# Seven block products for the second product of a mixture, with weight sums prepared during attention

### What is the reference?

```python
def reference(...):
    # 1. attention: a local band of 96 keys and 8 global keys, bias by distance
    scores = q @ k.T / sqrt(D) + bias;  scores = where(keep, scores, -1e9)
    x = softmax(scores) @ v                       # -> (1536, 512)
    # 2. first mixture: 8 experts, each token goes to its best one
    y[mask] = gate_w[mask] * (relu(xc[mask] @ w1[e]) @ w2[e]);  x = x + y
    # 3. second mixture: 4 experts, every token goes through all of them
    p = domain_probs / (domain_probs.sum(-1) + 1e-9)
    for e in range(4):                            # w1: 512 x 1024, w2: 1024 x 512
        h = relu(x @ w1[e])
        out += p[:, e:e+1] * (h @ w2[e])
```

### What was edited?

The second product of units 1 to 7 becomes seven block products too, 126 matmuls of 256 columns in a step, in three kinds of accumulation (`SECOND`, `SLOT`, `BLOCK`). Its left operand needs sums of hidden blocks, made by VectorE from `c11`, `c21`, `c22`; GpSimd makes six of the seven low parts, ScalarE the high parts. VectorE reads 21 results of 256 columns into `X` in a step where it read 6 of 512. The weights' block sums (13 tasks, four subtractions of 128 x 512 each) are made by GpSimd in attention from 1 MB loads and stored to DRAM (`tw_d`, 1 MB each); the second mixture loads them. The first unit stays as it was. `raw0` is put at another address, and one weight piece is loaded after attention's blocks.

```diff
 # SyncE, attention
+            def block_sums(n):
+                if n:
+                    sp.wait_ge(t_made, min(8 * n, SUMS))
+                    for i in range(2 * n - 2, min(2 * n, TASKS)):
+                        sp.dma_start(tw_d[i], stage_t[i % 2].rearrange("p a k d -> p (a k d)")).then_inc(t_st[i % 2], 16)
+                for i in range(2 * n, min(2 * n + 2, TASKS)):
+                    u = i // 2 + 1 + i % 2
+                    rows = m2w1_rows if i % 2 else m2w2_rows
+                    sp.dma_start(stage_raw[i % 2], rows[u // 2][u % 2]).then_inc(raw2_ld if i % 2 else raw1_ld, 16)
...
                         sp.wait_ge(o_done, 2 * n)
                         store_x((n - 1) // 2, (n - 1) % 2)
+                    block_sums(n)
+                for j in range(2):
+                    sp.wait_ge(t_st[j], LOADS[j])
+                load_piece(7)
 # GpSimd, attention
+            def block_sums(i):
...
+                pool.wait_ge(raw2_ld if i % 2 else raw1_ld, 16 * (i // 2 + 1))
+                wait(pool, t_st[i % 2], 16 * (i // 2))
+                pool.tensor_tensor(made[:, 0, :, :], a12, a11, ALU.subtract).then_inc(t_made, 1)
+                if i % 2:
+                    pool.tensor_tensor(made[:, 2, :, :], a22, a12, ALU.subtract).then_inc(t_made, 1)
+                    t2 = 1
+                else:
+                    pool.tensor_tensor(made[:, 1, :, :], a12, a22, ALU.subtract).then_inc(t_made, 1)
+                    t2 = 2
+                pool.wait_ge(t_made, 4 * i + 1)
+                pool.tensor_tensor(made[:, t2, :, :], a22, made[:, 0, :, :], ALU.subtract).then_inc(t_made, 1)
+                pool.wait_ge(t_made, 4 * i + 3)
+                pool.tensor_tensor(made[:, 3, :, :], a21, made[:, t2, :, :], ALU.subtract).then_inc(t_made, 1)
...
                 for n in range(1, NB):
+                    block_sums(2 * n - 2)
                     pool.wait_ge(k_lo, 2 * n + 2)
                     windows(n, 1, NI)
                     globals_(n)
+                    block_sums(2 * n - 1)
 # GpSimd, second mixture
+            def low_part(n, name, from_):
+                j = SLOT[name]
+                pool.wait_ge(hd_hi, hi_count(0, 1, n, name))
+                pool.tensor_tensor(slot_lo[j][:, :, :], from_, slot_hi[j][:, :, :].bitcast(F32), ALU.subtract).then_inc(pool_lo, 1)
...
+                low_part(n, "P1", c11)
+                low_part(n, "P7", slot_f[2])
+                pool.wait_ge(s_new, sums(0, 1, n, 4))
+                low_part(n, "P6", slot_f[3])
+                low_part(n, "P5", c21)
+                low_part(n, "P4", c22)
+                low_part(n, "P3", c11)
 # TensorE, second mixture
+            def later_outputs(m, half, b, second):
+                start = second and not b
+                for name in SECOND:
+                    slot, blk_ = SLOT[name], BLOCK[name]
+                    fresh = name in ("P1", "P7")
+                    for k in range(3):
...
+                        for x, (hp, wp) in enumerate(((0, 0), (0, 1), (1, 0))):
...
+                            h_ = slot_lo[slot] if hp else slot_hi[slot]
+                            for c in range(2):
+                                w_ = w2h[:, blk_, c, :] if not wp else w2l[:, blk_, c, :] if blk_ < 3 else t2l[:, blk_ - 3, c, :]
+                                mm = pe.matmul(out_, h_[:, c, k * P:(k + 1) * P], w_,
+                                               start=(fresh and x == 0 and c == 0), stop=(x == 2 and c == 1), skip_group_check=not fresh)
+                        mm.then_inc(m2y, 1)
 # VectorE, second mixture, 21 times in a step
+                    dve.scalar_tensor_tensor(X[:, t, d0:d0 + 256], ps[:, bank, c0:c0 + 256], p_, X[:, t, d0:d0 + 256],
+                                             ALU.mult, ALU.add).then_inc(acc_done, 1)
```

More of the change, by code:

```diff
@@ L354, in build @@
         raw1, raw2 = raw0[:, 0:4, :], raw0[:, 4:8, :]
+        w2h = over_at("w2h", [P, 7, 2, 256], F32R, SHARED_AT + 4 * 15360)
+        w2l = over_at("w2l", [P, 3, 2, 256], F32R, SHARED_AT + 4 * 18944)
+        t2l = over_at("t2l", [P, 4, 2, 256], F32R, RAW_AT + 4 * 2048)
+        t2f = at(raw0[:, :, :].rearrange("p a b -> p (a b)"), 2048, (4, 2, 256), "")
+        SLOT_AT = [AREA_AT, AREA_AT + 4 * 1536, AREA_AT + 4 * 3072, SHARED_AT + 4 * TMP_AT]
+        slot_hi = [over_at(f"slot_hi{j}", [P, 2, HT], F32R, SLOT_AT[j]) for j in range(4)]
+        slot_lo = [over_at(f"slot_lo{j}", [P, 2, HT], F32R, SLOT_AT[j] + 4 * 768) for j in range(4)]
+        slot_f = [None] + [at(area, 1536 * j + 768, (2, HT), "") for j in (1, 2)] + [at(shared, TMP_AT + 768, (2, HT), "")]
+        c11 = at(shared, TMP_AT + 1536, (2, HT), "")
+        c21 = at(shared, TMP_AT + 2304, (2, HT), "")
+        c22 = slot_f[1]
+        stage_raw = [at(shared, 14336 + 2048 * j, (4, 512), "") for j in range(2)]
+        stage_t = [at(shared, 18432, (4, 2, 256), ""), at(ringf, 14336, (4, 2, 256), "")]
         ps = ctx.enter_context(nc.psum_tensor("ps", [P, 8, 512], F32))
@@ L477, in build @@
         out_st = sem("out_st")
+        t_st = [sem(f"t_st{j}") for j in range(2)]
+        relus = sem("relus")
+        s_new = sem("s_new")
+        pool_lo = sem("pool_lo")
         block = ctx.enter_context(nc.Block())
@@ L518, in build, with by_new, by_next, hi_count @@
         LOCAL = (3, 4, 5, 0, 1, 2)
+        NEXT = ("P1", "P2", "P6", "P7", "P5", "P4", "P3")
+        SECOND = ("P1", "P7", "P6", "P2", "P5", "P4", "P3")
+        SLOT = {"P1": 0, "P7": 2, "P6": 3, "P2": 0, "P5": 2, "P4": 1, "P3": 3}
+        BLOCK = {"P1": 0, "P2": 1, "P3": 2, "P5": 3, "P7": 4, "P6": 5, "P4": 6}
+        HIGH = {"P1": 1, "P4": 2, "P7": 3, "P6": 4, "P2": 5, "P5": 6, "P3": 7}
+        LOW = {"P1": 1, "P7": 2, "P6": 3, "P5": 4, "P4": 5, "P3": 6}
+        FIRST_PART = {"P1": 1, "P2": 1, "P3": 2, "P6": 3, "P5": 3, "P7": 4, "P4": 4}
+        SECOND_PART = {"P7": 1, "P5": 1, "P6": 2, "P4": 2, "P1": 3, "P2": 3, "P3": 4}
+        TASKS = 2 * (NU - 1) - 1
+        SUMS = 4 * TASKS
+        LOADS = (16 * ((TASKS + 1) // 2), 16 * (TASKS // 2))
+        SUM_BANK = (2, 6, 7)
+        SIDE_BANK = (3, 4, 5)
+        def by_new(m, half, b, each, k):
+            return m * (4 * each) + ((2 * half + b - 2) * each + k)
+        def by_next(m, half, each, k):
+            return m * (2 * each) + ((half - 1) * each + k)
+        def hi_count(m, half, b, name):
+            return by_new(m, half, b, 7, 16 + HIGH[name])
+        def lo_count(m, half, b, name):
+            return by_new(m, half, b, 6, LOW[name])
+        def sums(m, half, b, k):
+            return by_new(m, half, b, 5, k)
+        def multiplied(m, half, b, k):
+            return by_new(m, half, b, 21, NT + k)
+        def taken(m, half, b, k):
+            return by_new(m, half, b, 21, NT + k)
+        def first_part(m, half, k):
+            return m * 8 + (half - 2) * 4 + 8 + k
+        def second_part(m, half, k):
+            return by_next(m, half, 4, 2 + k)
         def token_tile(b, k):
@@ L682, in _ @@
                         load_piece(2 * n - 6)
[L683 removed]
+                        if n < 6:
+                            load_piece(2 * n - 5)
                     if n:
@@ L692, in _ @@
             with sp.Else():
+                for n in range(NB):
+                    block_sums(n)
+                for j in range(2):
+                    sp.wait_ge(t_st[j], LOADS[j])
                 with sp.Fori(0, NI) as i:
@@ L820, in _ @@
                     globals_(n)
+                    block_sums(2 * n - 1)
             with pool.Else():
-                pool.nop()
+                for i in range(TASKS):
+                    block_sums(i)
             def gather_x(e):
@@ L1154, in step, with second_high @@
                     hidden(ps[:, 3 * f, 0:HT], 2 + f, 0)
[L1156 to L1174, removed]
+            def second_high(m, half, j):
+                if j < 2:
+                    act.wait_ge(raw2_ld, by_next(m, half, 32, LOADS[1] + 32))
+                    act.activation(w2h[:, 3 + 2 * j:5 + 2 * j, :, :].rearrange("p a k d -> p (a k d)"),
+                                   t2f[:, 2 * j:2 * j + 2, :, :].rearrange("p a k d -> p (a k d)"), ACT.Copy).then_inc(w2_hi, 1)
+                elif j == 2:
+                    act.wait_ge(raw1_ld, by_next(m, half, 32, LOADS[0] + 48))
+                    act.activation(w2h[:, 0:2, :, :].rearrange("p a k d -> p (a k) d"), raw1[:, :, 0:256], ACT.Copy).then_inc(w2_hi, 1)
+                else:
+                    act.activation(w2h[:, 2, :, :], raw1[:, 2:4, 256:512], ACT.Copy).then_inc(w2_hi, 1)
@@ new lines, in later_step @@
+            def later_step(m, half, b, last):
+                more = b and not last
+                for f in range(2):
+                    wait(act, pool_lo, by_new(m, half, b, 6, 0))
+                    act.wait_ge(prod, by_step(m, half, b, 14, 1 + f))
+                    act.activation(c11[:, f, :], ps[:, f, 0:HT], ACT.Copy).then_inc(copied, 1)
```

(238 more changed lines are left out.)

93 lines of the change are left out of this document (74 added, 19 removed).

### What did one profiled run look like?

The page is one execution under the profiler, slowest core; times in us unless marked ns, Lnnn a source line. Parts: engine busy times, 40 slices in busy tenths (PEclk is TensorE's granted clock), DMA queues, the critical chain, the costliest instruction groups (busy, mean ns, idle before and its releaser), DMA issues.

```text
span 746.8 us, 11269 instructions
## 1 busy us (share of the span) xinstructions
PE 735.7 (99%) x4182; PEld 648.2 (87%) x4182; DVE 462.6 (62%) x923; ACT 325.8 (44%) x586; POOL 88.0 (12%) x123
## 2 busy tenths in 40 slices
PE   8999999999999999999999999999999999999996
PEld 4999997688888889989899898998989989889895
DVE  6776776999999876544743752654574275365342
ACT  4666655589888534214221340431432234143130
POOL 4101000217246500000000000000000000000203
PEclk9999999999999999999999999999999999999999
DMA  9879951599996110300110020030011012000102
GB/s 157 171 182 274 255 167 44 210 386 380 372 303 121 49 44 1 113 0 1 57 57 0 10 105 1 1 112 0 0 60 53 0 32 81 0 1 0 56 28 84
DMA packets 85970, 74.12 MB, mean 99 GB/s; under 512 B 52642, under 2 KB 58788, under 8 KB 85924
## 3 DMA queue, kind: packets, MB, share of 16 engines
q1 hardware_dynamic: 81924, 64.97, 28.6%
q0 software_dynamic: 3456, 8.43, 4.2%
q10 hardware_dynamic: 544, 0.13, 0.1%
HBM read 67.19 MB, written 6.33 MB: 98 GB/s over the span
## 4 chain that ended last, share of the span: by engine, by line
PE 95%; DVE 2%; issue 1%; ACT 1%; DMA 0%; POOLq 0%; POOL 0%; DVEq 0%; SPq 0%
PE ps L2210 34%; PE ps L2176 31%; PE ps L2070 12%; PE ps L1869 3%; PE ps L1878 3%; PE ps L1894 3%; PE ps L1893 2%; PE ps L1843 2%; PE ps L1912 1%; PE ps L2043 1%; PE ps L1902 1%; DMA nn_i<-in_n_local 0%; PE ps L2037 0%; PE ps L2197 0%; PE ps L2119 0%
## 5 line engine op out<-in xcount | busy, mean ns | idle before, releaser
L2176 PE MATMUL ps<-xs,w1s 128*128 128x384 f32 x1344 | 237.1, 335 | 0.4 <-DVE xs_f L1711 0.4
L2176 PEld LDWEIGHTS ps<-xs,w1s 128*128 128x128 f32 x1344 | 233.7, 188 | 2.7 <-DVE xs_f L1711 0.7
L2210 PE MATMUL ps<-w2s,h_hi 128*128 128x512 f32 x760 | 234.5, 390 | 0.0
L2210 PEld LDWEIGHTS ps<-w2s,h_hi 128*128 128x128 f32 x760 | 142.2, 188 | 28.9
L2210 PE MATMUL ps<-w2s,h_lo 128*128 128x512 f32 x380 | 148.2, 390 | 0.0
L1760 DVE SCALAR_TENSOR_TENSOR X<-ps,prn,X 128x512 f32<-128x512 f32 x84 | 63.0, 750 | 121.8 <-PE ps L2210 121.3
L1122 ACT ACTIVATE shared<-ps 128x384 f32<-128x384 f32 x94 | 45.2, 488 | 183.3 <-PE ps L2176 183.3
L1728 DVE TENSOR_TENSOR shared<-ps,shared 128x384 f32<-128x384 f32 x96 | 52.2, 556 | 91.4 <-ACT shared L1122 68.1
L2210 PEld LDWEIGHTS ps<-w2s,h_lo 128*128 128x128 f32 x380 | 71.3, 188 | 14.9
L903 POOL DMA_INDIRECT out<-X,dst_i x12 | 11.6, 968 | 477.7 <-DVE X L1760 477.7
L1125 ACT ACTIVATE h_hi<-shared 128x384 fp32r<-128x384 f32 x96 | 49.7, 525 | 36.2 <-DVE shared L1728 36.2
(11 more groups left out here) (200 smaller groups left out, 846.9 us busy)
## 6 DMA issues: line engine op xcount, KB each, us to landing
ring<-in_moe_w SPq DMA_DIRECT2D x24, 1024.0 KB, 15.6
raw<-in_moe_w SPq DMA_DIRECT2D x16, 1024.0 KB, 5.0
shared<-in_moe_w SPq DMA_DIRECT2D x8, 1024.0 KB, 15.1
X<-in_v SPq DMA_DIRECT2D x16, 192.0 KB, 2.8
ys_d<-X SPq DMA_DIRECT2D x8, 384.0 KB, 3.3
X<-in_k SPq DMA_DIRECT2D x14, 192.0 KB, 4.1
shared<-in_q SPq DMA_DIRECT2D x14, 192.0 KB, 4.3
X<-in_v SPq DMA_DIRECT2D x16, 96.0 KB, 2.7
```

The lines of the kernel that those rows point to most:

```text
L2176: mm = pe.matmul(out_, w1s[:, wp, WI[name], c, f * P:(f + 1) * P], xs[:, 3 * b:3 * b + 3, xp, XI[name], c, :], start=(not onto and x == 0 ...
L2210: mm = pe.matmul(ps[:, 6 + k % 2, :], h_, w2s[:, wp, c, :], start=(x == 0 and c == 0), stop=(x == 2 and c == 3))
```

### What were the times without the change?

| what | value |
|---|---|
| three executions | 747.62, 747.97, 749.15 us |
| the profiled execution: span | 746.8 us |
| TensorE matmul busy | 735.7 us (99%), clock granted in full in nearly all slices |
| VectorE, ScalarE, GpSimd busy | 462.6, 325.8, 88.0 us |
| the chain that ended last | TensorE 95%: `outputs` 34%, `products` 31%, first mixture 12% |
| DMA share and rate, 30 to 45 us (attention, no weight pieces) | 0.62, 135 GB/s |
| DMA share and rate, 75 to 90 us (attention, with weight pieces) | 1.00, 269 GB/s |
| DMA share and rate, 165 to 180 us (first mixture, weights only) | 1.05, 383 GB/s |
| a 1 MB weight load in the second mixture, issue to landing | 5.0 us (median of 16) |

### Faster or slower?

Run time went up by 14.0%.

After the change the kernel takes 853.8 us (median of 4; 850.8 to 856.1) against 748.14 us before it on the same chip: a ratio of 1.140, 95% interval 1.138 to 1.143. That is 106 us slower, where 39 us slower was forecast, and outside the range of 762 to 804 us.

What follows compares the result with a forecast made beforehand. The prediction took TensorE to bound the kernel almost everywhere. It added 52 us lost in attention to 748 us and took off 13 us gained in the second mixture: 787 us, range 762 to 804.

Steps and rivals of the forecast that it cites:

- this mechanism: Attention: key copies wait inside a round of sums, stores and loads, 8 us more per block six times; 52 us taken.
- The step that failed: Attention: the next pair of loads is issued once both sums are done, behind two 1 MB stores; round about 22.5 us.
- The other terms: Attention round: two stores of 1 MB 5.5 us, then 5.0 us until the load lands; a block sum 5.2 us.
- The first round: Attention: some 6 us for the first round, besides 8 us more for each of six blocks.
- DMA traffic: Attention: 26 MB more is about 69 us of full traffic, said to point the same way as the round.
- GpSimd's subtractions: Attention: a subtraction of 512 elements takes 1.31 us, so a block sum of four is 5.2 us.
- The forecast sum: Attention: two block sums with 1.8 us of copies, 12.3 us, then stores and landing; a round of about 22.5 us.
- the step: Second mixture: 126 matmuls of 256 columns at about 0.12 us make 15.3 us, saving about 1.1 us a step.
- the gain: Second mixture: 14 changed steps save about 15 us, less 2 us for waits; 13 us gained.
- GpSimd's low parts: Second mixture: they must arrive in time; with VectorE's more, smaller reads, 2 us taken off for waits.

### Why was the prediction wrong?

**The main cause, and what the prediction had of it.** The weights' block sums that GpSimd makes in attention made every block wait for a serial round (load, sum, copies of the key windows, store, next load) of 28.3 us, where blocks had followed each other every 14.5 us; that moved the start of the first mixture from 139.7 to 246.8 us, 107 us, and is the whole loss. With the sums, their loads and their stores left out it starts at 139.9 us and the kernel takes 745.9 us. The prediction named this mechanism (key copies behind a sum, the sum behind a load, the load behind both former sums) and laid 52 us to it. The direction was right and the size half.

**The step that failed: when the loads are issued.** The prediction let the loads and the stores ahead of them follow the second sum, 5.2 us after the copies, and summed a round to 22.5 us (its terms make 22.8). SyncE works through its program in order, and ahead of the stores and loads stood the loads of `v` and the store of `x` for the block before. Those wait for that block's last products, and in TensorE's order the last products stand behind the first tiles of the new block, which wait for the very copies that the round holds up. So 11.0 us, not 5.2, passed between the copies and the load, 9.2 of them ahead of the store of `x`. With only the sums' transfers put ahead of those waits in SyncE's order, the mean round fell to 24.0 us, single rounds to 22.25 us, and the kernel from 853.8 to 822.7 us. The other terms held: a landing of 10.0 us behind the stores (10.5 forecast), a sum of 5.1 us (5.2).

**The first round was mis-sized too.** Some 6 us were put down for it; the second block's copies ended at 35.9 us in place of 19.7, 16.2 us later. The first load was issued at 21.25 us, behind the opening loads of `q`, `k` and `v`, and its sum began at 29.24 us. In all: 16.2 us for the first round, 87.7 for six rounds (169.6 us against 81.9), 3.2 behind the last copies, 107.1 us. The prediction counted 14.5 us for each of the six intervals before; the first had been 9.5 us, which is 5.0 us more of the miss.

**DMA traffic was no second proof.** The prediction saw 26 MB as 69 us of full traffic that "points the same way". The mean DMA share in attention was 0.75, as before (0.74). With the sums' transfers cut to 32 KB each the kernel still took 793.1 us: 60.7 us came back, as each round waits for a landing, and 45 us of loss stayed with hardly any bytes. With all bytes in place and only GpSimd's copies put ahead of the first sum it fell to 807.3 us. There the DMA share reached 1.08 to 1.12 from 75 to 120 us, so traffic can be the next limit, and TensorE still waited 22.9 us for copies. How the 61 us that this kernel still lay above the one without sums divide between these and SyncE's order stays open.

**GpSimd's subtractions were of the forecast size and mattered by half.** A subtraction took 1.26 to 1.28 us, where 1.31 was forecast. With subtractions of 16 elements the round fell by 3.4 us and the kernel to 829 us: only the sum ahead of the copies is in the chain. The forecast sum had both in it, and that happened to make up for a part of SyncE's wait that it lacked.

**The clock added a part that was not forecast.** After each wait for the copies, 10.0 us on average, TensorE went on at the lower of its two levels, 1.2 GHz: the granted clock was 0.50 from 63.9 to 69.0 us, behind a wait of 9.5 us. Its mean is 0.72 from 20 to 225 us, where it was 1.00 from 20 to 125 us, and six small logit matmuls took 1.28 us in place of 0.73. The Trainium skill, in "TensorE: Matmul & The Clock Gate", section "Loop structure matters more than you think", shows a loop with a DMA wait ahead of each matmul as the bad form, because TensorE runs cold in it. The trace agrees: the clock is 0.50 in the 5 us behind each of the waits that end at 63.9, 91.7 and 119.5 us. As the logit matmuls stand in the chain between copies and loads, the slow clock lengthened the round itself: TensorE's rows there take 6.9 us, and at the full clock, by the starts of the logit rows (0.59 us in place of 1.13), they would take about 3.6, an estimate. No run tests this by itself.

**The second mixture: the step was right, the gain was not.** 256-column matmuls were taken to be 0.12 us and measured 0.120; a step fell by 1.27 us (1.1 forecast). Fourteen steps at the new pace would have given 18.0 us (415.9 us against 433.9); only 5.0 arrived, where 13 were forecast. GpSimd's low parts, for which 2 us had been taken off, held TensorE up once, for 0.4 us. Nearly all the rest went at the second and third turn of TensorE's loop over experts: 6.7 us of idle time, with the clock at 0.77 and 0.89 in the 15 us from each turn's start. In the kernel without sums, the same loop written out took the time from 745.9 to 733.3 us and the changed units from 427.3 to 415.9 us with no idle time. The loop before the change had 624 matmuls in a turn and no wait; the new one has 840. What TensorE waits for there is not named by the profile; that it comes with the jump back is shown by the loop written out; whether it is the fetching of instructions no run shows.

**The end** became 2.5 us longer, from the last matmul to the last store, which the prediction left out.

### What carries over to other kernels?

Before work is put into an engine's free time, follow its waits all the way round through every engine's program order, the one that issues the DMAs above all: an issue that stands behind a wait for the previous block can close a loop through an engine that the work never touches. Free time of 12.8 us in a block was there on GpSimd; what was not there was a place in its order where waiting for a load held nobody up. The Trainium skill, in "Perfetto Trace Analysis", section "DMA Optimizations", says that, above all with loops or control flow, it may make sense to give the inputs to one engine that can issue DMAs and the outputs to another; no run here tries that.

### What was not expected of the hardware?

- A loop's turn can cost TensorE time: two stretches of 1.3 to 2.0 us each at the start of a turn of 840 matmuls and as many weight loads, none in a turn of 624; with the lower clock behind them 11.4 us in two turns (427.3 us against 415.9 with the loop written out).
- Behind the last long wait in attention TensorE stayed at its lower level for some 30 us, though its matmul rows lie back to back there (15.0 us busy from 210 to 225 us at a clock of 0.50, and the same from 225 to 240 at 0.53). The same stretch of the program had run at full clock before the change (1.00 from 97 to 127 us).

```profile
210.00:225.00 15.00, 15.00 (x77) 13.54 (x77) 5.57 (x24) 5.56 (x12) 0.00 (x0) 0.50 0.46 166
225.00:240.00 15.00, 15.00 (x75) 11.15 (x76) 7.26 (x24) 5.59 (x8) 0.00 (x0) 0.53 0.10 29
```
